# Decayed linear attention with its dims turned onto the partitions, and a second layer in steps of 512 tokens

### What does this kernel compute?

```python
B, H, S, D = 4, 8, 768, 48            # 3072 tokens, H * D = 384, d_ff = 2048
mag = np.sqrt(a_re * a_re + a_im * a_im)
scale = np.minimum(mag, 0.999) / (mag + 1e-06)
a_re_n, a_im_n = a_re * scale, a_im * scale
for t in range(S):                    # per head: a state of D x D complex numbers
    new_re = ar * S_re - ai * S_im
    new_im = ar * S_im + ai * S_re
    S_re, S_im = new_re + einsum('bhd,bhe->bhde', k[:, :, t], v[:, :, t]), new_im
    y[:, :, t] = einsum('bhd,bhde->bhe', q[:, :, t], S_re)
x = y as (3072, 384)
h = x @ w_in;   x = (max(h, 0) + log1p(exp(-abs(h)))) @ w_out      # first layer, softplus
h = x @ w2_in;  x = where(h > 0, h, exp(min(h, 0)) - 1) @ w2_out   # second layer, elu
```

### What was edited?

The inputs q, k, a_re and a_im also come with 128 (dim, head) pairs on the partitions and time on the free axis. The running sums of log magnitude and phase are VectorE scans along time over the whole batch, no longer matmuls; log, phase, q and k are prepared in that layout, and 12 DMAs from SBUF to SBUF a unit put the rotated q and k where the score matmuls read them, 96 numbers of a head on partitions. Only k is then turned by TensorE, for the additions to the state. These go into one PSUM bank that keeps the sum over a batch (no decay step, no addition on VectorE), and ScalarE copies it out each chunk. The last chunk of a batch has no such addition. GpSimd no longer squares a, scales q and k or splits weights: VectorE and ScalarE do. The PSUM bank for the state is taken from `hps`, which has 2 instead of 3; `gh` and `gl` have 2 buffers instead of 3. The first layer starts with its first weights, not with all. The second layer has 6 units of 512 tokens instead of 8 of 384. The loops are unrolled. The path for strongly decaying inputs, not taken with these, moves to GpSimd.

```diff
-    if kind == "L":
-        last = MM(ps[:, 0:HD], c_upto[:, :], t_mag[:, c, :], start=True, stop=True)
-    elif kind == "P":
-        last = MM(ps[:, 0:HD], c_upto[:, :], t_half[:, c, :], start=True, stop=not go_on)
-        if go_on:
-            last = MM(ps[:, 0:HD], c_last[:, :], before, start=False, stop=True)
-    elif kind == "D":
-        (24 matmuls 96x1 and 2 of 96x12: decay of the unit's chunks)
-    elif kind in T_KINDS:               # TQa, TKa, TQb, TKb: 16 a chunk
-        for i in range(HG):
-            last = nc.tensor.transpose(ps[0:D2, i * P:(i + 1) * P], src[:, c, h0 + i, :, :]..., c_ident[:, :])
+    elif kind == "T":                   # 8 a chunk, none for the last of a batch
+        for h in range(HG):
+            last = nc.tensor.transpose(ps[:, h * D2:(h + 1) * D2], kT[0:D2, i * HG + h, at_time(c)], c_ident[0:D2, 0:D2])

+    def add_to_state(c):
+        for h in range(H):
+            last = MM(sps[0:D2, h * D:(h + 1) * D], k2[:, h, :], vs[:, c % CH, h * D:(h + 1) * D],
+                      start=c % CPB == 0 and h == 0, stop=True, skip_group_check=True)

+    elif what == "pscan":               # VectorE, in place of the P matmuls
+        for kk in range(KT):
+            first = 0.0 if begins else p_carry[:, kk, :]
+            last = V.tensor_tensor_scan(x[:, kk, :], x[:, kk, :], w[:, kk, :], first, ALU.add, ALU.add)
+    elif what == "lscan":
+        for kk in range(KT):
+            last = V.tensor_tensor_scan(z[:, kk, :], z[:, kk, :], y[:, kk, :], first, ALU.add, ALU.subtract)

+    def turn(n):                        # SyncE: 12 DMAs SBUF to SBUF
+        u, t0, t = PASSES[n]
+        w, x, y, z = roles(u)
+        if u > 0:
+            dma.wait_ge(banked_out, n_banked("Y", u * CH - 1, 0))
+        for part, (q_src, k_src, k_dve, q_dve) in enumerate(((y, w, "kc", "qc"), (qq, kq, "ks", "qs"))):
+            for src, dst, ready, turned in ((q_src, qT, q_dve, q_turned), (k_src, kT, k_dve, k_turned)):
+                dma.wait_ge(prep[n], dve_n(ready))
+                for kk in range(KT):
+                    p0 = part * D + kk * D // KT
+                    dma.dma_start(dst[p0:p0 + D // KT, :, t0:t0 + t], src[:, kk, t0:t0 + t]).then_inc(turned[n], 16)

-    hps = [... for i in range(3)]
+    hps = [... for i in range(2)]
+    sps = ctx.enter_context(nc.psum_tensor("sps", [P, 512], F32))
+    TZ = 512
+    NZ = TOK // TZ
+    STEPS2 = NZ * FT                    # second layer: 96 steps of 512 tokens, before 128 of 384

     def hidden(g, between):
+        if u == 0 and f % 2 == 0:
+            pe.wait_ge(w_lo, W_ORDER.index(f // 2) + 1)
+        if g >= 2:
+            pe.wait_ge(g_sum, g - 1)
...
```

More of the change, by code:

```diff
@@ L39 @@
 TOK = B * S
+D2 = 2 * D
+HG = H // 2
 CH = 3
 TU = CH * P
+NU = TOK // TU
 UPB = S // TU
[L43 to L46, removed]
+NC = TOK // P
+CPB = S // P
+PASSES = [(0, c * P, P) for c in range(CH)] + [(u, 0, TU) for u in range(1, NU)]
+TZ = 512
+NZ = TOK // TZ
+STEPS1 = NU * FT
+STEPS2 = NZ * FT
 MAX_MAG = 0.999
@@ L84 @@
[L84 to L118, removed]
@@ L121 @@
[L121 to L130, removed]
@@ L161, in program, with prep_at @@
-def program(nc, q, k, v, a_re, a_im, w_in, w_out, w2_in, w2_out, upto, ident, last_all, twice, out):
+def prep_at(table, first, step, slot):
+    u, f = divmod(step, FT)
+    found = []
+    if u == 0 and (f, slot) in first:
+        found += [(1, what) for what in first[f, slot]]
+    if f < 6 and u > 0 and u + 1 < NU:
+        found += [(u + 1, what) for what in table.get((f + FT, slot), [])]
+    if u + 2 < NU:
+        found += [(u + 2, what) for what in table.get((f, slot), [])]
+    return found
@@ L170, in sem, with build @@
+def build(nc, ctx, turned_in, plain_in, weights, consts, y1, y_general, out):
+    qT_in, kT_in, aT_re, aT_im, v_in = turned_in
+    q_in, k_in, a_re, a_im = plain_in
     def sem(name):
@@ L178, in build @@
     wb_h, wb_l = sb("wb_h", [P, FT, KT, P], F32R), sb("wb_l", [P, FT, KT, P], F32R)
[L179 to L184, removed]
+    sp, gg = sb("sp", [P, 2, TZ]), sb("gg", [P, 2, TZ])
+    gh, gl = sb("gh", [P, 2, TZ], F32R), sb("gl", [P, 2, TZ], F32R)
+    x_even = [sb(n, [P, KT, TZ], F32R) for n in ("xh_even", "xl_even")]
+    with ExitStack() as scope:
+        stage = sb("stage", [P, W_SLOTS, WPIECE], F32, scope)
+    x_odd = [sb(n, [P, KT, TZ], F32R) for n in ("xh_odd", "xl_odd")]
+    xh, xl = zip(x_even, x_odd)
+    y_sb = sb("y_sb", [P, KT, TZ])
     with ExitStack() as scope:
@@ L383, in _ @@
                 if i == 6:
                     load_a(1)
+            for n in range(CH):
+                turn(n)
             load_qk(1)
-            general(0, 0, 0)
-            load_v(1)
-            load_a(2)
-            with dma.Fori(0, B - 2) as b:
-                for par in range(UPB):
-                    beside1(b, par)
-            beside1(B - 2, 0)
-            beside1(B - 2, 1, with_a=False)
-            general(NU - 1, B - 1, 1)
-            dma.wait_ge(x_lo, NU * KT)
-            stores(NU - 2, y1)
+            for c in range(CH):
+                general(c)
+                load_v(c + CH)
+                if c == 0:
+                    load_w(NPIECE - 1)
@@ L398, in _ @@
+            load_a(2)
+            for u in range(NU - 1):
+                if u > 0:
+                    stores(u - 1, y1)
+                turn(u + CH)
+                if u + 2 < NU:
+                    load_qk(u + 2)
+                for c in range((u + 1) * CH, (u + 2) * CH):
+                    general(c)
+                    if c + CH < NC:
+                        load_v(c + CH)
+                if u + 3 < NU:
+                    load_a(u + 3)
+            dma.wait_ge(x_lo, NC)
             for i in range(NPIECE):
+                if i == W2_SLOTS:
+                    stores(NU - 2, y1)
@@ L460, in _ @@
+            PO.memset(g_pow[:, 0:1], 0.5)
+            PO.memset(g_pow[:, 1:2], -1.0).then_inc(g_block, 1)
+            chain = 0
+            for n in range(CH):
+                check(n)
+            for u in range(NU):
+                if u > 0:
+                    check(u + CH - 1)
+                for c in range(u * CH, (u + 1) * CH):
+                    chain = general(c, chain)
         @block.scalar
@@ L602, in split, with split_x2 @@
                 nc.scalar.copy(hi, stage).then_inc(hi_sem, 1)
[L604 to L605 removed]
+            def split_x2(z):
+                u = NU + z
+                act.wait_ge(x2_loaded, 16 * (z + 1))
                 act.wait_ge(h_done, (u - 1) * FT)
[L607 to L614 removed]
@@ L660, in _ @@
-            exp_and_log()
+                nc.scalar.copy(xh[u % 2][:, :, :], x_in[:, :, :]).then_inc(x2_hi, 1)
+            table(EXP_LOG)
             pieces = iter(range(NPIECE))
-            def split_pieces(n):
-                for _ in range(n):
+            for what, n_pieces in (("sq", 1), ("inv", 2), ("abs", 0), ("den", 2), ("atan", 0), ("logs", 2)):
+                for n in range(CH):
+                    prepare(what, n, load=n == 0, back=what == "logs" and n == CH - 1)
+                for _ in range(n_pieces):
@@ L682, in _ @@
-            general(0, 0, 0)
-            for c in range(KT):
-                evacuate(f"X{c}", 0, 0)
-            for what, more in (("atan", False), ("logs", True)):
-                early_stage(what, 1, more)
-            assert next(pieces, None) is None
-            act.wait_ge(w_lo, NPIECE)
-            for f in range(2):
-                softplus(0, f, 0)
-            unit1(0, 0, FIRST)
-            unit1(0, 1)
-            with act.Fori(1, B - 1) as b:
-                for par in range(UPB):
-                    unit1(b, par)
@@ L696, in _ @@
-            unit1(B - 1, 0, units_left=1)
-            unit1(B - 1, 1, units_left=0)
-            with act.Fori(B, 2 * B - 1) as b:
-                for par in range(UPB):
-                    unit2(b, par)
-            unit2(2 * B - 1, 0)
-            unit2(2 * B - 1, 1, last=True)
+            for what in ("exps", "trig"):
+                for n in range(CH):
+                    prepare(what, n, load=n == 0, back=n == CH - 1)
+            for _ in range(2):
+                split(next(pieces), weight_parts, w_loaded, w_hi)
@@ new lines, in _ @@
+            for c, whats in enumerate((("sq",), ("inv", "abs"), ("den",))):
+                for i in range(2):
+                    evacuate("T", c, i)
+                evacuate("Y", c, 0)
+                evacuate("G", c, 0)
+                evacuate("X", c, 0)
+                for what in whats:
+                    prepare(what, CH)
+                split(next(pieces), weight_parts, w_loaded, w_hi)
+            prepare("atan", CH, back=False)
+            prepare("logs", CH)
+            for _ in range(2):
+                split(next(pieces), weight_parts, w_loaded, w_hi)
@@ new lines, in _ @@
+            for g in range(2):
+                softplus(g, 0)
+            for step in range(STEPS1 + STEPS2):
+                u, f = divmod(step, FT)
```

(205 more changed lines are left out.)

1199 lines of the change are left out of this document (488 added, 711 removed).

### What did one profiled run look like?

One profiled execution on the slowest core, in us unless ns is written; L12 is line 12 of the kernel. 1 busy time (PEld: TensorE's weight loads), 2 busy tenths in 40 slices (PEclk: granted clock), 3 DMA queues, 4 the chain that ended last, 5 costly groups with the idle time before them and its releaser, 6 DMA issues.

```text
span 1232.8 us, 19386 instructions
## 1 busy us (share of the span) xinstructions
PE 1126.0 (91%) x6896; PEld 1085.1 (88%) x6896; DVE 758.2 (62%) x1285; ACT 637.6 (52%) x1079; POOL 144.1 (12%) x72
## 2 busy tenths in 40 slices
PE   0677997899999898998999999999999999999998
PEld 0466896898998897898898899999999999999998
DVE  7786466676686786776776634695545455454543
ACT  6745555665575565566556634663334334333333
POOL 2382100300200300300300100360000000000000
PEclk9878898899899999899899899999999999999999
DMA  5231101101101101101100000431101001011000
GB/s 195 90 122 39 39 1 59 59 1 59 58 2 59 59 1 58 61 2 59 59 1 21 20 1 2 141 102 40 39 1 38 19 19 38 0 38 38 2 20 20
DMA packets 21732, 51.86 MB, mean 42 GB/s; under 512 B 2176, under 2 KB 12672, under 8 KB 21632
## 3 DMA queue, kind: packets, MB, share of 16 engines
q1 hardware_dynamic: 21632, 50.64, 12.5%
HBM read 41.19 MB, written 9.44 MB: 41 GB/s over the span
## 4 chain that ended last, share of the span: by engine, by line
PE 72%; DVE 13%; ACT 7%; issue 6%; DMA 1%; DVEq 0%; SPq 0%; ACTq 0%; POOL 0%; POOLq 0%
PE hps L1120 10%; PE hps L1122 10%; PE hps L1121 10%; PE acc L1137 9%; PE acc L1138 9%; PE acc L1139 9%; PE aps L1075 3%; PE aps L1081 3%; PE aps L1090 3%; PE aps L1093 2%; DVE gl L929 2%; PE aps L1096 2%; DVE gg L918 2%; DVE gh L924 2%; ACT sp L579 1%
## 5 line engine op out<-in xcount | busy, mean ns | idle before, releaser
L918 DVE SCALAR_TENSOR_TENSOR gg<-hps,sp 128x384 f32<-128x384 f32 x256 | 142.2, 555 | 317.0 <-ACT sp L591 176.0
L589 ACT ACTIVATE sp<-hps 128x384 f32<-128x384 f32 x128 | 62.9, 491 | 233.3 <-PE hps L1122 231.1
L1120 PE MATMUL hps<-xh,wa_h 128*128 128x384 f32 x384 | 151.5, 395 | 1.6 <-issue 1.2
L1137 PE MATMUL acc<-gh,wb_h 128*128 128x384 f32 x384 | 148.3, 386 | 2.2 <-DVE gl L929 2.2
L1122 PE MATMUL hps<-xh,wa_l 128*128 128x384 f32 x384 | 136.4, 355 | 0.0
L1121 PE MATMUL hps<-xl,wa_h 128*128 128x384 f32 x384 | 136.1, 354 | 0.0
L1138 PE MATMUL acc<-gl,wb_h 128*128 128x384 f32 x384 | 134.2, 349 | 0.0
L1139 PE MATMUL acc<-gh,wb_l 128*128 128x384 f32 x384 | 134.0, 349 | 0.0
L1139 PE MATMUL acc<-gh,wa_l 128*128 128x384 f32 x384 | 128.3, 334 | 0.0
L1120 PE MATMUL hps<-xh,w2a_h 128*128 128x384 f32 x384 | 128.3, 334 | 0.0
L1121 PE MATMUL hps<-xl,w2a_h 128*128 128x384 f32 x384 | 128.3, 334 | 0.0
(11 more groups left out here) (128 smaller groups left out, 2322.0 us busy)
## 6 DMA issues: line engine op xcount, KB each, us to landing
qs<-q_dram SPq DMA_DIRECT2D x8, 576.0 KB, 4.0
ks<-k_dram SPq DMA_DIRECT2D x8, 576.0 KB, 5.2
vs<-v_dram SPq DMA_DIRECT2D x8, 576.0 KB, 3.8
y<-y_sb SPq DMA_DIRECT2D x24, 192.0 KB, 1.9
x_in<-y SPq DMA_DIRECT2D x8, 576.0 KB, 4.4
out_dram<-y_sb SPq DMA_DIRECT2D x24, 192.0 KB, 1.9
re<-a_re_dram SPq DMA_DIRECT2D x7, 576.0 KB, 3.8
im<-a_im_dram SPq DMA_DIRECT2D x7, 576.0 KB, 4.8
```

Source lines behind the costliest of these rows:

```text
L589: A(e, hps[ring3(j)[0]][:, 0:TU], ACT.Relu, scale=-1.0).then_inc(elu_step, 1)
L918: V.scalar_tensor_tensor(whole, hps[r][:, 0:TU], 0.0, sp[:, j % 2, :], ALU.max, ALU.add).then_inc(g_step, 1)
L1120: MM(hps[r][:, 0:TU], w_h[:, f, kk, :], x_h[:, kk, :], start=kk == 0, stop=False)
L1137: MM(acc[d][:, 0:TU], w_h[:, f, d, :], gh[:, r, :], start=f == 0, stop=False)
```

### What were the times without the change?

| what | value |
|---|---|
| measured time, median of 3 (lowest to highest) | 1236.4 us (1235.47 to 1239.69) |
| span of the profiled execution | 1232.8 us |
| TensorE busy | 1126.0 us, 91% |
| VectorE busy | 758.2 us, 62% |
| ScalarE busy | 637.6 us, 52% |
| GpSimd busy | 144.1 us, 12% |
| chain that ended last | TensorE 72%, VectorE 13%, ScalarE 7%, issue 6% |

### What happened to the run time?

Change in run time: +12.2%.

The changed kernel takes 1387.0 us (median of 4 runs, 1384.1 to 1388.3) against 1235.9 us of the kernel before (4 runs): a ratio of 1.122, with a 95% interval of 1.119 to 1.125. It is 151 us slower, where 106 us less were forecast.

A forecast was written before the change was run, and what follows sets the result against it. The prediction took TensorE to bound both layers. From 1236 us it took 90 for seven first-layer units, 8 for the start and 8 for the second layer: about 1130 us, range 1090 to 1180 us.

The forecast's parts named there:

- TensorE bounds both layers: Both layers: TensorE sets the pace; a first-layer unit takes about 96 us, some 46 us of it attention and waits.
- strongest way to end slower: First layer: VectorE and DMAs turning q and k limit units, scores wait; 100 us a unit, about 1250 us; slower 0.04.
- Work removed from TensorE: First layer, per unit: sums 5 us, 28 of 48 transposes 6 us, 24 decay matmuls about 4 us; 15 us gone.
- Bursts will stall TensorE more often, with one bank less: First layer: added VectorE and ScalarE work and one `hps` bank less take 2 to 3 us off the 15 a unit.
- The start: 8 us earlier: Kernel start: first `hidden`, at 95 us before, comes some 8 us earlier, though 36 turning DMAs stand in that path.
- The second layer: 8 us less: Second layer: 1728 matmuls of 512 columns instead of 2304 of 384 save about 8 us of fixed cost.
- `gl`, VectorE's subtraction for the low part, from 806 ns down with GpSimd silent: VectorE: the `gl` subtraction may fall from 806 ns as GpSimd is silent; no new time given.

### Why was the prediction wrong?

The main cause, stated outright: each unit of the first layer waits for the DMAs that bring the rotated q and k into the layout of the score matmuls. With these DMAs left out for seven of the eight units and nothing else changed, the kernel took 1273.4 us instead of 1387.0 us; its span fell by 113.4 us and TensorE's wait for turned data by 113.7 us. That is three quarters of the 151 us by which the kernel became slower. Of the rest, the first layer begins 36.0 us later, without those DMAs it is still 9.6 us longer than before, and the second layer gives 9.1 us back.

- **"TensorE bounds both layers", and the turning DMAs cost nothing in a unit.** This is the step that failed. The prediction took each unit of the first layer for TensorE's own work and took 13 us off it. Of the DMAs that turn q and k it named those of the start alone, without a price; the 12 of each later unit are no term of the sum. TensorE waited 18.7 us a unit for them. They did appear in the prediction's strongest way to end slower, with VectorE as the limit beside them, as a unit of 100 us and 1250 us in all. That sentence had the waiting scores right and was too mild, as the units took 113 to 116 us; VectorE was not the limit, with 58.7 us of work in a unit of 115.9 us. What had not been worked out was the time from the last rotated k to a fixed place in TensorE's program. In one unit it is 4.3 us of issues still to come (525.6 to 529.9 us) and 12.5 us of landing from the issue of the last DMA, while less than two steps lay between.
- **What the bytes and the issues cost.** The 12 DMAs of a unit move 12 x 192 KiB = 2.36 MB; from the first issue at 520.15 us to 541.9 us that is 21.7 us or 108 GB/s, with the DMA engines 99% busy. With a quarter of the bytes in the same number of DMAs and rows, one landed in 2.2 us and the kernel took 1313.1 us; the rest, 40 us, went only when the DMAs went. The Trainium skill, in "DMA: Bandwidth & Descriptors", section "Where 436 GB/s comes from", puts the ceiling of SBUF to SBUF transfers at 435 GB/s, for 16 ports together. By that figure the 2.36 MB are an estimate of 5.4 us; the trace shows 21.7 us, and the measurement decides. The measured rate is a quarter of that ceiling, which is what four of the 16 ports would carry by the same figure (an estimate). Each of these DMAs writes to 16 partitions; no run spread them over more, so it is not shown that this is the reason. The Trainium skill says in the same page's section "Issuing engines are not separate DMA queues" that DMAs issued from several engines share the same 16 engines, so another issuing engine would save issue time only. By the trace that is the smaller part, 40 of 113 us at most; it was not tried.
- **Work removed from TensorE: 15 us a unit, 105 us in seven.** Mis-sized. TensorE's busy time in the first layer fell by 59.4 us (679.9 to 620.5 us). Each matmul record weighted with the clock granted at its time gives 640.8 us of work at the full clock before and 561.2 us after (an estimate), so 80 us less, 11 us a unit. Transposes had been priced from the start of the kernel before, 16 in 3.76 us, where the granted clock was 0.50; beside the first layer four take 0.44 us, so 28 are 3 us and not 6. The small decay matmuls there are busy 4.24 us for 48, so a unit's 24 are 2 us and not 4. The rows of the kernel before: the clock of that stretch of the start, four transposes, and the decay matmuls (span, TensorE, its weight loads, granted clock, DMA share, GB/s).

```profile
48.80:55.40 6.60, 4.46 (x20) 3.54 (x21) 5.82 (x13) 5.37 (x7) 0.95 (x1) 0.50 0.00 0
```

```profile
453.09 0.44 PE aps L1075 x4
```

```profile
440.00:640.00 200.00, 4.24 (x48) 4.38 (x48) 0.96 0.11 37
```

- **The clock, which the sum did not have.** Of the 80 us of work removed, 20 us went back because TensorE did more of its work at the lower of its two levels (1.2 GHz): by the same estimate that cost its busy time 39.1 us before and 59.3 us after. Over the wait of 19 us the granted clock is 0.54 in the mean, between the levels 0.5 (1.2 GHz) and 1 (2.4 GHz); behind it the lower level holds for some 5 us more, in which pieces of the chain with one 384-column matmul are 0.32 us long, where they are 0.18 us later.

```profile
541.98:547.00 5.02, 5.02 (x23) 5.02 (x24) 0.69 (x1) 0.99 (x2) 0.00 (x0) 0.56 0.69 238
547.00:560.00 13.00, 12.50 (x94) 11.97 (x94) 7.16 (x11) 7.00 (x14) 0.00 (x0) 1.00 0.06 17
```

  The Trainium skill, in "TensorE: Matmul & The Clock Gate", section "HAM oscillation — how this bites in real kernels", describes a kernel whose DMA waits put the array back to its slow clock each time. The trace agrees at the long wait shown here: 0.54 granted in the stretch of the wait, and 0.56 in the 5 us behind it. But the long waits are not where most of the low clock comes from. With the turning DMAs of seven units left out, TensorE's busy time in the first layer was 626.7 us, no less than 620.5 us, and the low clock cost it 66.3 us; with the table loads gone as well, and fewer short waits for a bank, it cost 40.0 us.
- **"Bursts will stall TensorE more often, with one bank less": 2 to 3 us a unit.** Mis-sized: TensorE waited 92.1 us for the step that frees a bank of hidden sums, 13 us a unit. Two banks alone are not it: the kernel before with two buffers took 1242.0 instead of 1236.0 us. ScalarE's long blocks are a part of it. In the kernel after, a table load, three operations for sine and cosine and another table load take 6.1 us ahead of the softplus, and the exponentials ahead of them wait 6 us for VectorE in program order. With the turning DMAs of seven units left out this wait was 89.9 us; with ScalarE's table loads gone as well it was 53.7 us, and the kernel took 1213.8 instead of 1273.4 us. What holds the rest was not found, and a third bank in the changed kernel was not tried.
- **The start: 8 us earlier was forecast, it came 36.0 us later.** The prediction said that 36 turning DMAs stood in the path and did not price them. They are issued one after the other from 63.1 to 84.9 us. With all turning DMAs left out the first layer began at 116.4 instead of 131.2 us, and the kernel took 1250.5 us. Of the other 21 us an estimated 12 us are TensorE's work at half the pace: its weight loads there take 331 ns, against 191 ns in the start of the kernel before. The rest was not separated.
- **The second layer: 8 us less.** Right: 9.1 us less from the first to the last matmul start (397.2 to 388.1 us), and 6.9 us with the end of the kernel (406.5 to 399.6 us). That fits the reason given, that 1728 matmuls of 512 columns pay a fixed part fewer times than 2304 of 384.
- **`gl`, VectorE's subtraction for the low part, from 806 ns down with GpSimd silent.** Right: 559 ns, with GpSimd busy 4.0 instead of 144.1 us. It did not make the first layer shorter, as TensorE's waits grew.

```profile
L841 DVE TENSOR_TENSOR gl<-gg,gh 128x384 fp32r<-128x384 f32 x128 | 71.5, 559 | 4.4
```

### What carries over to other kernels?

When a matmul or transpose is replaced by a DMA inside SBUF, price it as a chain with a deadline: the last producer, the issues on one queue, the bytes at the rate that such DMAs have shown, the landing, and the place of the first reader in the program. Here an estimated 11 us a unit of TensorE's work were saved and 19 us of waiting were bought. Take the price of a removed instruction from the stage that it is removed from, at that stage's clock. Before moving a stage in an in-order program, look at what each engine has to do at the new place. With the second half of a unit's preparation placed up to three steps earlier, and all else as in the changed kernel, the wait for turned data fell by 59.3 us, but ScalarE then came 52.2 us late to empty `acc`, the sums of `project`; the kernel took 1344.3 instead of 1387.0 us, 43 us less and not the 84 us that hiding 12 us of each of the seven waits would give.

### What did the runs show of the hardware that was not expected?

- These DMAs from SBUF to SBUF (128 rows of 1536 bytes, written to 16 partitions each) kept the 16 DMA engines 99% busy at 112 GB/s. In the first 30 us of the same kernel, loads from HBM ran at 194 GB/s with the engines 56% busy. So a byte took the engines about three times as long: 0.99/112 against 0.56/194.

```profile
0.00:30.00 30.00, 0.00 (x0) 0.00 (x0) 17.79 (x32) 19.41 (x33) 0.32 (x6) 1.00 0.56 194
```

  By the packet records of the trace, a row of 1536 bytes took 227 ns in the burst of the unit above (median of 1536 rows) and 65 ns in the loads from HBM at the start. But rows of 384 bytes to the same 16 partitions, in the run with a quarter of the bytes, took 22 ns. That run issued 48 KiB every 0.63 us, an estimated 78 GB/s; the kernel after issues 192 KiB in that time, 312 GB/s. So it is not each row that is slow: these DMAs behaved as if held to about 110 GB/s together. Whether the source in SBUF, the 16 partitions of the destination or the row length makes that limit is open.

- In the chain of the kernel after, three scans of 384 elements are one piece of 2.83 us, and in the groups one takes 942 to 1001 ns; a two-operand VectorE operation on 384 elements takes 559 ns.
- In the start of the kernel after the granted clock is listed as 1.00, while the additions to the state take 2.56 us there. They take 2.48 us once later, at a listed 0.50 (355.9 to 358.3 us), and 1.37 us in the kernel before at a listed 1.00 (55.6 to 69.0 us). The trace has no clock record before 136.8 us of the kernel after, and where there is none the views show 1.00. So the durations, and not the listed clock, tell that TensorE ran at the lower level in this start.
